# Other chunks for the attention work between the batch tiles of layer 1

### Which function is being tuned?

```python
def sm_attn(qq, kk, vv):
    s = scale * np.matmul(qq, kk.transpose(0, 1, 3, 2))
    s = s - np.max(s, axis=-1, keepdims=True)
    a = np.exp(s)
    a = a / (np.sum(a, axis=-1, keepdims=True) + 1e-09)
    return np.matmul(a, vv)
p_packed = sm_attn(p, k, v)
x = sm_attn(q, p_packed, p_packed)         # then tokens x (heads*dims) = 4608 x 512
# layer 1 (w_in 512 x 2048, w_out 2048 x 512)
h = x @ w_in
x = (h * np.tanh(softplus(h))) @ w_out      # Mish
# layer 2, same sizes
h = x @ w2_in
y = (h - np.tanh(h)) @ w2_out
```

### Which lines change?

In the batch tiles T = 2 to 8 the small products go to other chunks. The two `scores_p` move from chunks 2 and 3 to 3 and 5, the packed rows from 8 to 9, the two `scores_q` from 9 and 10 to 10 and 11. The blocks of packed @ w_in move from chunks 11, 13 and 15 and chunk 1 of the next tile to 12, 14 and chunks 0 and 2 of the next tile. The work of ScalarE and VectorE on them moves with them; `W_AT` changes, and the transfers of a tile are put in another order. In the tile of left-over tokens the first nine loads of layer 2's weights are issued between the stores of the new ones.

```diff
-    W_AT = (0, 0, 4, 7, 7, 8, 8, 9, 11, 12, 12, 14, 14, 15)
+    W_AT = (0, 0, 2, 4, 6, 6, 7, 8, 9, 10, 10, 13, 13, 14)
...
             for T in range(2, NU1):
                 b = batch_of(T)
+                more, still_more = b + 1 < B, b + 2 < B
+                if b > 1:
+                    load_w_in(b, NF - 1)
                 make_w(T, 0, 2)
-                if b + 1 < B:
+                store_y1(T - 1)
+                if more:
                     load_w_in(b + 1, 0)
-                store_y1(T - 1)
-                if b + 1 == B:
+                if still_more:
+                    load_kp(b + 2, 0)
+                make_w(T, 2, 3)
+                if more:
+                    regroup_a1(NR * (b + 1))
+                else:
                     load_x(0)
-                for r in range(NR):
-                    if b + 2 < B:
-                        load_kp(b + 2, r)
-                    if b + 1 < B:
-                        regroup_a1(NR * (b + 1) + r)
+                make_w(T, 3, 4)
                 store_rest(T, 0)
-                make_w(T, 2, 5)
+                if still_more:
+                    load_kp(b + 2, 1)
+                if more:
+                    regroup_a1(NR * (b + 1) + 1)
+                make_w(T, 4, 7)
                 store_rest(T, 1)
-                if b + 1 == B:
+                make_w(T, 7, 8)
+                if still_more:
+                    load_v(b + 2, 0)
+                    load_v(b + 2, 1)
+                elif not more:
                     load_left(0)
                     load_left(1)
-                make_w(T, 5, 7)
-                if b + 2 < B:
-                    load_v(b + 2, 0)
-                    load_v(b + 2, 1)
+                make_w(T, 8, 9)
+                if still_more:
                     load_q(b + 2, 0)
-                make_w(T, 7, 8)
-                if b + 2 < B:
+                make_w(T, 9, 11)
+                if still_more:
                     load_q(b + 2, 1)
-                if b + 1 < B:
+                store_rest(T, 2)
+                if more:
                     load_w_in(b + 1, 1)
-                store_rest(T, 2)
-                make_w(T, 8, 11)
-                if b + 1 < B:
+                make_w(T, 11, 13)
+                if more:
                     load_w_in(b + 1, 2)
-                make_w(T, 11, 13)
-                if b + 1 < B:
-                    load_w_in(b + 1, 3)
+                make_w(T, 13, WB)
                 store_rest(T, 3)
-                make_w(T, 13, WB)
             load_left(2)
             load_left(3)
-            make_w(NU1, 0, 2)
+            make_w(NU1, 0, 1)
             store_y1(NU1 - 1)
-            make_w(NU1, 2, 6)
+            make_w(NU1, 1, 3)
             for m in range(NSLOT):
                 load_w(m)
-            make_w(NU1, 6, WB)
+                make_w(NU1, 3 + m, 4 + m)
+            make_w(NU1, 3 + NSLOT, WB)
...
             def attention(b, c):
-                if c == 1:
+                G = NR * (b + 1)
+                if c == 0 and b > 1:
+                    packed_w(b, NF - 2)
+                elif c == 2:
                     packed_w(b, NF - 1)
                 elif b + 1 == B:
                     return
-                elif c == 2 or c == 3:
-                    scores_p(NR * (b + 1) + c - 2)
-                elif c == 8:
-                    packed_rows(NR * (b + 1))
-                    packed_rows(NR * (b + 1) + 1)
-                elif c == 9 or c == 10:
-                    scores_q(NR * (b + 1) + c - 9)
-                elif c == 11 or c == 13 or c == 15:
-                    packed_w(b + 1, (c - 11) // 2)
+                elif c == 3 or c == 5:
+                    scores_p(G + c // 5)
+                elif c == 9:
+                    packed_rows(G)
+                    packed_rows(G + 1)
+                elif c == 10 or c == 11:
+                    scores_q(G + c - 10)
+                elif c == 12 or c == 14:
+                    packed_w(b + 1, c // 2 - 6)
```

More of the change, by code:

```diff
@@ L775, in attention @@
                     return
-                elif c == 2 or c == 3:
-                    scores_p(NR * (b + 1) + c - 2)
-                elif c == 8:
-                    packed_rows(NR * (b + 1))
-                    packed_rows(NR * (b + 1) + 1)
-                elif c == 9 or c == 10:
-                    scores_q(NR * (b + 1) + c - 9)
-                elif c == 11 or c == 13 or c == 15:
-                    packed_w(b + 1, (c - 11) // 2)
+                elif c == 3 or c == 5:
[7 more added lines that the diff above has]
+                    packed_w(b + 1, c // 2 - 6)
             def attention_late(b, c):
-                if b + 1 < B and c == 8:
+                if b + 1 < B and c == 9:
                     tr_packed(NR * (b + 1))
@@ L1114, in before_chunk @@
                 elif T < NU1:
-                    if c == 1:
+                    if c == 0 and b > 1:
+                        round_pw(b, NF - 2)
+                    elif c == 2:
                         round_pw(b, NF - 1)
-                    elif b + 1 < B and (c == 11 or c == 13 or c == 15):
-                        round_pw(b + 1, (c - 11) // 2)
+                    elif b + 1 < B and c == 14:
+                        round_pw(b + 1, 1)
             def after_chunk(T, c):
@@ L1143, in after_chunk @@
                     if b + 1 < B:
-                        if c == 2 or c == 3:
-                            exp1(NR * (b + 1) + c - 2)
-                        elif c == 10:
+                        if c == 3 or c == 5:
+                            exp1(NR * (b + 1) + c // 5)
+                        elif c == 11:
                             exp2(NR * (b + 2))
                             exp2(NR * (b + 2) + 1)
-                        elif c == 13:
-                            round_a2(NR * (b + 2))
-                            round_a2(NR * (b + 2) + 1)
+                        elif c == 12:
+                            round_pw(b + 1, 0)
+                        elif c == 13 or c == 14:
+                            round_a2(NR * (b + 2) + c - 13)
                     elif c >= 12:
@@ L1431, in before_chunk @@
                 elif 2 <= T < NU1:
-                    if c == 0 and T > 2:
+                    if c == 1 and b > 1:
                         lo_pw(b, NF - 2, 0)
                         lo_pw(b, NF - 2, 1)
-                    elif c == 1:
+                    elif c == 2:
                         lo_pw(b, NF - 1, 0)
@@ L1439, in before_chunk @@
                         return
[L1440 to L1449, removed]
+                    elif c == 3 or c == 5:
+                        find_max1(G + c // 5)
+                    elif c == 4 or c == 6:
+                        transpose_a1(G + c // 6)
+                        invert_sum1(G + c // 6)
+                    elif c == 9:
                         drain_packed(G)
@@ L1453, in before_chunk @@
                         drain_packedT(G + 1)
[L1454 to L1462, removed]
+                    elif c == 10 or c == 11:
+                        transpose_s2(u + c - 10)
+                        find_max2(u + c - 10)
+                        subtract2(u + c - 10)
+                    elif c == 12:
                         find_sum2(u)
                         normalise2(u)
-                    elif c == 12:
+                    elif c == 13:
                         lo_pw(b + 1, 0, 0)
@@ L1469, in before_chunk @@
                         normalise2(u + 1)
-                    elif c == 13:
                         transpose_a2(u)
+                    elif c == 14:
                         transpose_a2(u + 1)
-                    elif c == 14:
-                        lo_pw(b + 1, 1, 0)
-                        lo_pw(b + 1, 1, 1)
                         lo_a2(u)
@@ L1478, in before_chunk @@
                         lo_a2(u + 1)
+                        lo_pw(b + 1, 1, 0)
+                        lo_pw(b + 1, 1, 1)
                 elif T == 1:
```

### What does the profiler show before the change?

How to read it: one execution, slowest core, us unless ns; L and a number is a source line. 1 busy time by engine, 2 the same in 40 slices (tenths; PEclk the granted TensorE clock), 3 DMA queues, 4 the chain that set the end, 5 groups by cost and what they waited for, 6 DMA issues and landing times.

```text
span 1417.6 us, 22806 instructions
## 1 busy us (share of the span) xinstructions
PE 1386.8 (98%) x8516; PEld 1156.4 (82%) x8516; DVE 769.2 (54%) x1093; ACT 702.9 (50%) x1252; POOL 150.0 (11%) x182
## 2 busy tenths in 40 slices
PE   5999999999999999999999999999999999999999
PEld 3888878787777878788888888888888888888899
DVE  5653443425343342523536596667855795668566
ACT  4646454555546454544444445444544454444453
POOL 0001222312121231213410000000000000000000
PEclk9999999999999999999999999999999999999999
DMA  7844565556656563434756777768776777676898
GB/s 250 290 143 149 190 210 175 195 153 210 196 188 209 181 218 106 149 138 134 263 167 193 248 213 226 206 196 264 211 222 192 258 219 225 191 225 207 273 367 327
DMA packets 206126, 296.97 MB, mean 209 GB/s; under 512 B 58304, under 2 KB 79040, under 8 KB 206016
## 3 DMA queue, kind: packets, MB, share of 16 engines
q1 hardware_dynamic: 206016, 295.50, 65.2%
HBM read 239.99 MB, written 55.44 MB: 208 GB/s over the span
## 4 chain that ended last, share of the span: by engine, by line
PE 86%; DMA 4%; issue 4%; ACT 2%; POOL 2%; DVE 1%; SPq 0%; ACTq 0%; POOLq 0%; DVEq 0%
PE y_ps L883 9%; PE y_ps L885 9%; PE y_ps L884 9%; PE h_ps L883 7%; PE h_ps L884 7%; PE h_ps L885 7%; PE y_ps L833 7%; PE y_ps L834 7%; PE y_ps L835 7%; PE h_both L816 5%; PE h_both L818 4%; PE h_both L817 4%; PE at_ps L729 2%; DMA w_products<-w_new 1%; POOL w_new L633 1%
## 5 line engine op out<-in xcount | busy, mean ns | idle before, releaser
L1313 DVE TENSOR_TENSOR g_lo<-g_all,g_hi 128x512 fp32r<-128x512 f32 (+1 forms) x144 | 92.3, 641 | 279.4 <-ACT g_hi L1012 279.1
L833 PE MATMUL y_ps<-g_hi,w_out_hi 128*128 128x512 f32 (+2 forms) x640 | 238.0, 372 | 1.9 <-DVE g_lo L1313 1.9
L834 PE MATMUL y_ps<-g_lo,w_out_hi 128*128 128x512 f32 (+2 forms) x640 | 237.5, 371 | 0.0
L835 PE MATMUL y_ps<-g_hi,w_out_lo 128*128 128x512 f32 (+2 forms) x640 | 236.1, 369 | 0.0
L997 ACT ACTIVATE g_all<-h_both 128x512 f32<-128x512 f32 x112 | 66.9, 597 | 219.5 <-PE h_both L818 219.3
L816 PE MATMUL h_both<-a_hi,up_hi 128*128 128x256 f32 (+2 forms) x512 | 159.7, 312 | 7.2 <-DVE a_lo L1274 5.2
L818 PE MATMUL h_both<-a_hi,up_lo 128*128 128x256 f32 (+2 forms) x512 | 152.3, 297 | 0.0
L817 PE MATMUL h_both<-a_lo,up_hi 128*128 128x256 f32 (+2 forms) x512 | 152.2, 297 | 0.0
L816 PEld LDWEIGHTS h_both<-a_hi,up_hi 128*128 128x128 f32 x512 | 97.5, 190 | 51.2 <-issue 39.8
L835 PEld LDWEIGHTS y_ps<-g_hi,w_out_lo 128*128 128x128 f32 x640 | 120.8, 189 | 19.6
L833 PEld LDWEIGHTS y_ps<-g_hi,w_out_hi 128*128 128x128 f32 x640 | 120.8, 189 | 18.1 <-DVE g_lo L1313 2.3
(11 more groups left out here) (139 smaller groups left out, 2691.7 us busy)
## 6 DMA issues: line engine op xcount, KB each, us to landing
w_ring<-w_products SPq DMA_DIRECT2D x560, 256.0 KB, 3.0
w_in_raw<-in_moe_w_in SPq DMA_DIRECT2D x30, 1024.0 KB, 5.4
w_products<-w_new SPq DMA_DIRECT2D x112, 256.0 KB, 2.3
v_nat<-in_v SPq DMA_DIRECT2D x16, 640.0 KB, 5.3
kT<-in_k SPq DMA_DIRECT2D x16, 576.0 KB, 4.5
qT<-in_q SPq DMA_DIRECT2D x16, 576.0 KB, 6.2
w_raw<-in_moe_w_out SPq DMA_DIRECT2D x16, 512.0 KB, 4.0
x_raw<-x_layer SPq DMA_DIRECT2D x16, 512.0 KB, 5.7
```

What stands on the lines that cost most here:

```text
L833: nc.tensor.matmul(y_ps[j][:, 0:width1], w_out_hi[:, c, js], gh, start=c == 0, stop=False)
L834: nc.tensor.matmul(y_ps[j][:, 0:width1], w_out_hi[:, c, js], gl, start=False, stop=False)
L835: last = nc.tensor.matmul(y_ps[j][:, 0:width1], w_out_lo[:, c, js], gh, start=False, stop=c == FC - 1)
L1313: nc.vector.tensor_tensor(g_lo1[:, n % 3, 0:width1], g_source(n), g_hi1[:, n % 3, 0:width1].bitcast(F32), ALU.subtract).then_inc(g_lo_read ...
```

### What were the times without the change?

| | us |
|---|---|
| median of 3 | 1418.22 (1416.12 to 1418.59) |
| the profiled execution | 1419.41 |
| its span | 1417.6 |
| PE busy | 1386.8 (98%) |
| DVE busy | 769.2 (54%) |
| ACT busy | 702.9 (50%) |
| POOL busy | 150.0 (11%) |

### Faster or slower?

Run time went down by 0.64%.

The changed kernel takes 1408.12 us (median of 4, 1407.86 to 1409.94), the kernel before 1417.80 us. The ratio is 0.9936, 95% interval 0.9919 to 0.9953. It was run once more beside the experiments: 1408.39 against 1416.35 us, ratio 0.9945 (0.9930 to 0.9960). So it is some 8 to 10 us faster.

What follows compares the result with a forecast made beforehand. TensorE was taken to bound layer 1's batch tiles, so only its few waits and their clock cost could be gained. Terms: -3.6 - 3.6 - 0.8 + 1.0 = -7.0 us, giving 1411.5 us, range 1408 to 1417.

Steps and rivals of the forecast that it cites:

- Scores apart: Layer 1 batch tiles: second score product no longer waits for the first's exponential; 6 x 0.6 = 3.6 us gained.
- Raw weights first: Last batch tile: layer 2's weight block goes before the left-over loads; 1.9 us wait, about 1.7 us clock, 3.6 us gained.
- The w_in blocks: The one wait for a w_in block, 1.6 us, may go, stay or move to another tile; 0.8 us counted gained.
- Against it: 1 us allowed as loss for new waits at the regrouping of the second half's weights and at the tile edge.

### Why was the prediction right in direction and range, and wrong in three of its terms?

The forecast was 1411.5 us, range 1408 to 1417, faster with a chance of 0.80. The kernel takes 1408.12 us against 1417.80: faster, at the lower edge of the range, by 9.7 us where 7.0 had been forecast. That it lies inside the range, by 0.12 us, is partly luck: errors of both signs met in the sum.

**The main cause.** TensorE set the pace and had few waits; the change took three kinds of them away. The largest is the second scores product, which stood for ScalarE's exponential in six tiles. With it alone put one chunk later the kernel took 1411.31 us against 1417.04, 5.7 of the 10 us. The other two are late transfers near the end of layer 1. With the block of layer 2's raw weights alone issued ahead of the left-over tokens the kernel took 1415.48 us, with the loads alone put between the stores in the left-over tile 1416.16 us, a difference that the times alone don't separate from zero. The three together, in two runs, took 1407.04 and 1405.30 us against 1417.04 and 1416.35. The two late transfers together are worth about 4 us, from 1411.31 to 1407.04.

**Scores apart: right mechanism, mis-sized.** The prediction counted 6 x 0.6 = 3.6 us. It set the idle time of 0.94 us on the trace's row of matmuls against the 0.35 us that the row of weight loads shows when nothing is waited for, and took the difference. These two rows don't measure the same gap: the same wait stood as 0.94 us on one and as 1.34 us on the other. With the second product put a chunk later the gap on the weight-load row fell from 1.34 to 0.35 us, on the matmul row from 0.94 to none listed, and each undisturbed tile became 1.0 us shorter: 6.1 us in six. The wait as listed, 5.7 us in 6, was very nearly the whole price. ScalarE reaches the exponential only behind Mish and the split of g, and then needs 1.28 us for the table load and 0.74 us for the exponential. The Trainium skill ("ScalarE: Activation LUTs", section "What ACT_TABLE_LOAD costs") gives 1283 ns for the load, which the trace matches, and counts 2.66 us for a switch with its drain; here the load began 0.02 us after the instruction ahead of it and the exponential 0.02 us after the load, so the measured price is 1.3 us.

**Raw weights first: right, with a chance in its size.** The forecast of 3.6 us was made of 1.9 us of wait and 1.7 us of clock. The last batch tile fell by 3.75 us in the trace with that edit alone and by 3.7 in the whole change. The median of that edit fell by only 1.6 us (interval 0.4 to 4.1). The prediction took the lower clock from one trace as if every execution had it, and not every one has: with only the left-over tile changed TensorE still waited 1.7 us at this place, the clock stayed at 1.00, and the tile took 67.63 us, against 69.38 with the lower clock. How often it falls, and so how much of the 3.6 us an average execution gains, wasn't measured.

**The left-over tile: missed.** The prediction had no term for the loads put between the stores, though the trace before showed TensorE standing 1.9 us for the low part of Mish's result (`g_lo`) and a granted clock of 0.85 in the next 10 us. Nine loads of 256 KB went out together there; the store of a new weight was issued behind them and landed only 6.5 us later, and ScalarE, which needed its buffer, stood 6.6 us. With the loads alone put between the stores the wait and the lower clock went, and the tile took 41.96 us instead of 45.76. The median fell by 0.9 us, from 1417.04 to 1416.16, and its interval (3.5 us gained to 0.9 us lost) includes no gain at all; the 3.8 us are those of the trace. It is the same shape as the raw weights: one small transfer that an engine needs, behind many that nobody needs yet. The second wait of 1.9 us on the list should have been followed to its cause.

**The w_in blocks: wrong sign.** The prediction counted 0.8 us gained because the distance from load to use stays two chunks. The whole change waits 3.1 and 3.5 us for them in its two traces, against 1.6 us before. With the blocks and the order of transfers left as they were and the three edits made, the trace has no such wait in the batch tiles, and the kernel took 1405.30 us beside 1408.39 for the whole change (in earlier runs 1407.04 and 1408.12). The traces put the price of the rest of the change at some 3 us. The step that failed is that an equal number of chunks means an equal time for the load. All nine waits stand at the third block, whose load goes out behind the stores of two new weights, 3.1 us after the product ahead of it began instead of 1.2, and then has 6.8 to 6.9 us where it had 7.7 to 8.0 before. So the likely cause is the new order in the queue, with the chunks at which the new weights are made, and not the chunks of the blocks; no run tried either alone.

**Against it: the allowance wasn't needed.** 1 us was set aside for the regrouping of the first softmax's weights and for ScalarE's row at the tile edge. No wait of TensorE for either is in the list of waits after the change.

**Layer 2** took 1.9 us more in the first trace after. It is no answer to the change: over seven traces it took 693.5 to 696.9 us, with 0.6 to 2.5 us of waits for the ring of weights, and it took 693.7 us in the kernel before and 693.5 with only the left-over tile changed.

In sum, what was forecast too small or not at all (2.5 us for the scores, 3.8 or less for the left-over tile), and the 1 us that was set aside, outweigh the raw weights, which may give less than 3.6 us on average, and the w_in blocks, where 0.8 us gained became about 1.5 to 2 us lost.

### What carries over to other kernels?

When the bounding engine is 98% busy, list all its waits over the span and follow each of more than a microsecond to the transfer or the table load that made it; leave none unpriced, and compare gaps only on one row of the trace. In one queue that every transfer shares, put the small transfer whose buffer an engine waits for ahead of bulk loads that are needed later, or between them. Check the distance from load to use in microseconds and not in chunks: a load is issued only when what stands ahead of it in the queue has been issued. A reordering that comes with such fixes needs a run of its own: here, in one pair of runs, it took back about 3 of the 11 us that the fixes gave.

### What did the runs show of the hardware?

The length of a short wait alone doesn't decide what the granted clock does behind it. After waits of 1.9 to 2.2 us the mean clock of a stretch of 10 us behind them was 0.83 to 0.85 in five places (two in the kernel before; after a late w_in block, after the wait for `g_lo` and after a wait in layer 2 in the kernel with the scores apart), between the levels of 1.2 and 2.4 GHz. After waits of 2.1 us (raw weights first), 1.7 us (left-over tile alone) and 1.6 us (the w_in block before) it stayed at 1.00, and none of the six waits of 0.9 us in the batch tiles before was followed by a fall. Over 10 us each such fall costs 0.15 to 0.17 x 10 = 1.5 to 1.7 us, almost as much again as the wait.

The executions of the kernel before lie up to 12 us apart (1411.74 to 1423.39), and two edits gain 3.8 us in a trace and 1 to 2 us in the median. The clock has a part in the first: with the scores apart the six executions with a mean clock of 0.996 or less took 1412.09 to 1418.22 us, the six above it 1407.21 to 1410.53. It isn't all of it, as three executions of the kernel before took 1419.22 to 1420.25 us at 0.999 and 1.000. That the clock explains the second was not shown, since only a trace tells where it falls. The Trainium skill ("TensorE: Matmul & The Clock Gate", section "What's actually happening") says that the gate follows how busy the engine has recently been, in a window that runs free of the kernel, so that the moment of a change differs between runs. The different outcomes after nearly equal waits agree with that.

A store that was issued behind nine loads of 256 KB landed about 6.5 us after its issue, where the median of such stores was 2.3 us: a queue that is free to issue is not a queue that is empty.
